# Gated token rows: scaled on VectorE and transposed with the identity, in place of a product with a diagonal of gates

### Which function is being tuned?

```python
x = attn_out.transpose(0, 2, 1, 3).reshape(1536, 512)     # B=2, S=768, H*D=512
logits = x @ w_gate + modality_bias[modality_id]          # 8 experts
e_idx = argmax(logits, axis=1)
gate_w = softmax(logits)[arange(N), e_idx]
for e in range(8):
    mask = e_idx == e
    h = maximum(x[mask] @ w1[e], 0.0)                     # 512 -> 1024
    out[mask] = gate_w[mask, None] * (h @ w2[e])          # 1024 -> 512
h = out @ w_in                                            # 512 -> 2048
y = (h * clip(h + 3.0, 0.0, 6.0) / 6.0) @ w_out           # 2048 -> 512
```

### Which lines change?

The diagonals are not built any more. The six gates of a batch, which stand in PSUM in sorted order, are copied to `gate_sorted`; VectorE multiplies each gathered tile in place by the gate of each row (a number per partition), and TensorE transposes the scaled tile with the identity. TensorE's wait for the gather and the diagonal becomes one wait for the scaled tile; the wait for the gather moves to VectorE.

```diff
-        diag = sb("diag", [P, NTB, P])
+        gate_sorted = sb("gate_sorted", [P, NTB])
...
-            def gate_diagonals(b):
-                wide = [P, NTB, P]
+            def sorted_gates(b):
                 dve.wait_ge(s_sid, 2 * b + 2)
-                dve.tensor_tensor(diag[:, :, :], ident.unsqueeze(1).to_broadcast(wide),
-                                  ps[:, BR, R_GATE:R_GATE + NTB].unsqueeze(2).to_broadcast(wide), ALU.mult)\
-                   .then_inc(s_diag, 1)
+                dve.tensor_copy(gate_sorted[:, :], ps[:, BR, R_GATE:R_GATE + NTB]).then_inc(s_sg, 1)
+                dve.wait_ge(s_sg, b + 1)
+
+            def gated_rows(t):
+                dve.wait_ge(s_srt[t % 4], 16 * (t // 4 + 1))
+                dve.tensor_scalar(rows[:, t % NTB, :], rows[:, t % NTB, :], gate_sorted[:, t % NTB:t % NTB + 1], None,
+                                  ALU.mult).then_inc(s_gr, 1)
...
-            gate_diagonals(0)
+            sorted_gates(0)
+            gated_rows(0)
+            gated_rows(1)
...
             w_lo_part(0, 0, 0)
             sorted_lo(0)
+            gated_rows(2)
             sorted_lo(1)
+            gated_rows(3)
             logit_rows(1)
             sorted_lo(2)
             sorted_lo(3)
+            gated_rows(4)
+            gated_rows(5)
             w_lo_part(0, 0, 1)
             w_lo_part(0, 1, 0)
 
             def slot(s, index=None):
                 for j in range(J1):
+                    if index == 1 and j < NTB:
+                        gated_rows(NTB + j)
...
                     if index == 0 and j == 7:
                         all_slots()
-                        gate_diagonals(1)
+                        sorted_gates(1)
...
             def sorted_transposes(t):
-                pe.wait_ge(s_diag, t // NTB + 1)
-                pe.wait_ge(s_srt[t % 4], 16 * (t // 4 + 1))
+                pe.wait_ge(s_gr, t + 1)
                 if t >= 2:
                     pe.wait_ge(s_xl, t - 1)
                 for c in range(KC):
-                    ins = pe.matmul(ps[:, TB + t % 2, c * P:(c + 1) * P], rows[:, t % NTB, c * P:(c + 1) * P],
-                                    diag[:, t % NTB, :], start=True, stop=True)
+                    ins = pe.transpose(ps[:, TB + t % 2, c * P:(c + 1) * P], rows[:, t % NTB, c * P:(c + 1) * P], ident)
                 ins.then_inc(s_st_t, 1)
```

More of the change, by code:

```diff
@@ L219, in build @@
         s_gp = sem("s_gp")
-        s_diag = sem("s_diag")
+        s_sg = sem("s_sg")
+        s_gr = sem("s_gr")
         s_first = sem("s_first")
```

### Where does the old version spend its time?

How to read it: one execution, slowest core, us unless ns; L and a number is a source line. 1 busy time by engine, 2 the same in 40 slices (tenths; PEclk the granted TensorE clock), 3 DMA queues, 4 the chain that set the end, 5 groups by cost and what they waited for, 6 DMA issues and landing times.

```text
span 499.0 us, 7949 instructions
## 1 busy us (share of the span) xinstructions
PE 484.2 (97%) x2973; PEld 417.6 (84%) x2976; DVE 249.4 (50%) x430; ACT 206.2 (41%) x340; POOL 51.4 (10%) x67
## 2 busy tenths in 40 slices
PE   7799999999999999999999999999999999999995
PEld 3587878998999999998888888888888888888883
DVE  6365966658544435436533444454334545543331
ACT  5345546225334425335433434443334444433331
POOL 2163360023000000000000000300000030000003
PEclk9999999999999999999999999999999999999999
DMA  7799879445343242422332222423322252310002
GB/s 226 125 328 302 268 245 353 171 143 155 122 137 110 86 169 85 149 103 85 123 128 88 84 85 84 170 96 123 117 88 84 84 169 84 107 63 3 0 0 85
DMA packets 48487, 65.19 MB, mean 131 GB/s; under 512 B 4802, under 2 KB 32579, under 8 KB 48451
## 3 DMA queue, kind: packets, MB, share of 16 engines
q1 hardware_dynamic: 39986, 54.87, 33.5%
q0 software_dynamic: 1920, 6.29, 3.7%
q10 hardware_dynamic: 6544, 3.54, 2.4%
HBM read 58.01 MB, written 6.29 MB: 129 GB/s over the span
## 4 chain that ended last, share of the span: by engine, by line
PE 89%; DVE 4%; DMA 2%; ACT 1%; SPq 1%; issue 1%; POOL 0%; ACTq 0%; DVEq 0%
PE ps L1103 13%; PE ps L1135 13%; PE ps L1105 13%; PE ps L1137 13%; PE ps L1104 13%; PE ps L1136 13%; PE ps L972 2%; PE ps L1073 2%; PE ps L1003 2%; PE ps L999 1%; PE ps L1064 1%; DMA w_raw<-in_moe_w 1%; PE ps L983 1%; PE ps L1017 1%; DMA row<-in_row 1%
## 5 line engine op out<-in xcount | busy, mean ns | idle before, releaser
L840 DVE TENSOR_TENSOR w_lo<-w_raw,w_hi 128x1024 fp32r<-128x1024 f32 x80 | 94.6, 1222 | 65.6 <-ACT w_hi L515 65.6
L1103 PE MATMUL ps<-x_hi,w_hi 128*128 128x512 f32 (+2 forms) x320 | 120.3, 376 | 1.9 <-DVE h_lo L870 1.1
L1105 PE MATMUL ps<-x_hi,w_lo 128*128 128x512 f32 (+2 forms) x320 | 119.2, 373 | 0.0
L1104 PE MATMUL ps<-x_lo,w_hi 128*128 128x512 f32 (+2 forms) x320 | 118.8, 371 | 0.0
L515 ACT ACTIVATE w_hi<-w_raw 128x1024 fp32r<-128x1024 f32 x80 | 80.5, 1052 | 53.1 <-PE ps L1137 50.9
L927 DVE SCALAR_TENSOR_TENSOR stage<-stage,ps 128x512 f32<-128x512 f32 x48 | 33.0, 687 | 101.2 <-ACT stage L605 100.2
L605 ACT ACTIVATE stage<-ps,half 128x512 f32<-128x512 f32 x48 | 33.1, 689 | 117.6 <-PE ps L1105 117.6
L1135 PE MATMUL ps<-w_hi,h_hi 128*128 128x512 f32 x192 | 75.9, 395 | 0.0
L1137 PE MATMUL ps<-w_hi,h_lo 128*128 128x512 f32 x192 | 75.4, 393 | 0.0
L1136 PE MATMUL ps<-w_lo,h_hi 128*128 128x512 f32 x192 | 74.7, 389 | 0.0
L1103 PEld LDWEIGHTS ps<-x_hi,w_hi 128*128 128x128 f32 x320 | 60.1, 188 | 10.5 <-issue 1.3
(11 more groups left out here) (141 smaller groups left out, 465.5 us busy)
## 6 DMA issues: line engine op xcount, KB each, us to landing
w_raw<-in_moe_w SPq DMA_DIRECT2D x32, 512.0 KB, 4.7
w_raw<-in_moe_w_in SPq DMA_DIRECT2D x24, 512.0 KB, 3.3
w_raw<-in_moe_w_out SPq DMA_DIRECT2D x24, 512.0 KB, 4.8
qk_in<-in_qk SPq DMA_DIRECT2D x16, 384.0 KB, 5.5
kv_in<-in_kv SPq DMA_DIRECT2D x15, 384.0 KB, 5.3
x_scratch<-stage ACTq DMA_DIRECT2D x16, 192.0 KB, 5.5
kv_in<-in_kv ACTq DMA_DIRECT2D x1, 384.0 KB, 3.9
mask<-powers SPq DMA_DIRECT2D x6, 64.0 KB, 4.6
```

Source lines behind the costliest of these rows:

```text
L840: dve.tensor_tensor(w_lo[p % 2][:, part, :], w_raw[p % 4][:, part, :], w_hi[p % 2][:, part, :].bitcast(F32), ALU.subtract).then_inc(s_wlo, 1)
L1103: pe.matmul(bank_out, sh_, mh_, start=(z == 0), stop=False)
L1104: pe.matmul(bank_out, sh_, ml_, start=False, stop=False)
L1105: ins = pe.matmul(bank_out, sl_, mh_, start=False, stop=(z == len(pairs) - 1))
```

### How long did it take before?

| what | value |
|---|---|
| time, median of 3 (lowest to highest) | 503.25 us (503.07 to 503.25) |
| the profiled execution: its own time / span | 500.86 / 499.0 us |
| TensorE matmul busy | 484.2 us (97%) |
| VectorE busy | 249.4 us (50%) |
| ScalarE busy | 206.2 us (41%) |
| GpSimd busy | 51.4 us (10%) |
| chain that ended last, TensorE / VectorE | 89% / 4% |
| mean granted TensorE clock | 0.996 |

### What did the forecast say?

TensorE was taken to bound the kernel where the change acts, except VectorE at the first slot's approach and the first two slots' boundary. The tile, approach and boundary terms summed to about -2.7 us: 500.5 us, range 499.4 to 501.9.

### Did it help?

Run time went down by 0.89%.

The changed kernel took 497.45 us (median of 5, 497.27 to 498.47), the kernel before 503.07 us beside it (median of 5, 501.20 to 503.25): ratio 0.9911, 95% interval 0.9893 to 0.9928. The two profiled executions differ by less: 500.86 us before, 497.27 us after, 3.6 us.

A forecast was written before the change was run, and what follows sets the result against it.

The forecast's parts named there:

- approach to the first slot: About 74 to 78.6 us, VectorE ending the wait: two scalings in series against shorter transposes, about -0.25 to +0.3 us.
- Seven tiles on TensorE's path: Seven of twelve changed tiles shorten TensorE's chain, each giving back 0.34 to 0.45 us, together 2.4 to 3.1 us.
- boundary of the first two slots: VectorE ends the wait: diagonal becomes a small copy, one scaling enters ahead of the residue of h, -0.3 to 0 us.
- The other scalings hidden behind TensorE: Eight of twelve VectorE scalings of 128x512 hide behind TensorE; each priced from half of 0.69 us up to 0.69 us.
- The way to the slower side: Transpose costs a product, scaling a diagonal; VectorE chains grow about 0.9 and 0.2 us: 504.4 us; slower by over 0.2%: 0.05.

### Why the prediction had the mechanism right and the time wrong

The main cause of the measured gain is that a float32 transpose of a 128x128 block holds TensorE half as long as a float32 product of the same block: a tile's four blocks take 0.44 us in the chain instead of 0.89 us, in four records instead of eight. With the transposes put in alone, the diagonals still built, the kernel took 497.91 us, a ratio of 0.9927 to the kernel before; with the scaling alone, the products kept, 501.91 us, a ratio of 1.0001. The forecast named this mechanism. What failed in it is first its starting point, 503.25 us, with which it put the spread between executions of the kernel before at nothing, and second the size of the gain, 2.7 us, where the traces show 3.6 us.

- **The time named: wrong mainly by its starting point.** The forecast took 2.7 us off 503.25 us. By the traces the change takes 3.6 us off (76.09 us become 72.52 us between the first `x_hi` of sorted rows and the end of the last tile's transposes). With 3.6 us it would have named 499.7 us, still 2 us above the measured 497.45 us. Those 2 us are the kernel before: its three times of 503.07 to 503.25 us were near the upper end of what it does, and its profiled execution, 500.86 us, already said so. Over 23 later executions it had a median of 501.57 us and a range of 500.52 to 503.91 us, and 4 of them took more than 503 us. 501.57 less 3.6 us is 498.0 us, near the 497.45 and 497.75 us that the changed kernel took in two sessions. So of the first comparison's 5.6 us about 2 us are the spread of the executions, and the rest is the change.
- **The size of the gain: 0.9 us short.** The forecast's terms, taken in their middles, add up to 2.9 us, not to the 2.7 us that it named. Of the rest about 0.4 us is the price of a tile, 0.1 us the approach to the first slot and 0.2 us the boundary and what lies beside it.
- **Seven tiles on TensorE's path: right, and sized too low.** The forecast was 0.34 to 0.45 us a tile, 2.4 to 3.1 us in all. Two transpose records in the chain (0.22 us) gave the right 0.11 us each. The other end took the busy time of a group of three transposes (8.8 us for 16 groups, 0.55 us) for four, and busy time includes the length of a last record beyond the start of its successor. The chain of the changed kernel shows 0.44 us for four, so 7 times 0.45 us is 3.15 us. The stretch with two of these tiles (the first slot) became 0.96 us shorter, that with five (the second slot, from the boundary on) 2.36 us. The Trainium skill, "TensorE: Matmul & The Clock Gate", section "Terms", calls the transpose mode four times faster for float32; 0.89 us against 0.44 us is a factor of two here.
- **The approach to the first slot (from the first high part of sorted rows to the first product of the slot, forecast -0.25 to +0.3 us): right.** It changed by -0.07 us (4.90 to 4.83 us), as the balance that was forecast of shorter transposes and two scalings in series. With the transposes alone it was 0.79 us shorter (4.11 us), since the 16 records of tiles 2 and 3 stood on the chain (2.04 us); the two scalings between the residues give 0.72 us of that back. This is where the scaling costs: with the products kept it made the approach 0.44 us longer.
- **The boundary of the first two slots (forecast -0.3 to 0 us): right in size, wrong on one tile.** It changed by -0.18 us. The forecast had the transposes of the first tile behind the boundary run while TensorE waits. In the changed kernel they wait for their tile's scaling, and both are on the chain (0.40 and 0.66 us), where the residue of `h` was (0.49 us). What VectorE saves on the diagonal (0.86 us against a copy of 0.15 us) is lost there for the most part: with the scaling and the old products the boundary and the stretch behind it together took 37.56 us against 37.47 us before, and with the transposes the scaling in place of the diagonal makes them 34.93 us against 35.19 us.
- **The other scalings hidden behind TensorE: right.** The first slot's stretch takes 32.79 us with the transposes alone and 32.76 us with the whole change, the second slot's 24.06 and 23.97 us, so the scalings in them cost nothing, and from the end of the last tile on the kernels take 349.2 us each. A scaling's 0.48 us lie within the estimate of half of 0.69 us to 0.69 us. The forecast counted eight hidden scalings; with two in the approach and one at the boundary nine of the twelve are left.
- **The way to the slower side** (a transpose as dear as a product, a scaling as dear as the diagonal, 504.4 us) did not come: neither price held.

What stays open: no execution of the kernel before that took 503 us was traced. That its extra time lies ahead of the first slot is shown on one of 503.36 us of the kernel with the scaling alone, which first reached the sorted rows 2 us later than the profiled kernel before and took 0.45 us longer from there on. Why the three times that the forecast started from all lay above 503 us is not known.

### What carries over to other kernels?

A float32 product with a diagonal looks free because it does a transpose and a scaling at once, but on the engine that bounds the kernel it cost twice the transpose: 0.89 us against 0.44 us a tile. Moving the scaling to an engine with slack costs nothing where other work hides that engine, and can cost at the few places where that engine ends the wait (0.4 us here in all, against 4.0 us that the transposes take off), so look at each place by itself. Before a gain is taken off a measured time, compare that time with the profiled execution's: here they differed by 2.4 us, more than half the gain. When start-up varies by 2 us, cut the traces at an event just ahead of the change and compare from there: 0.05 us became readable in a time that spreads over 3 us.

### What did the runs show of the hardware?

One short cast on VectorE took 3.61 us in the execution with the scaling alone, and 0.17 us in the other five traces. The timeline of that execution (start us, us, engine, line):

```profile
27.13 1.00 POOL L380 TENSOR_TENSOR qsT<-qk_in,powers 128x384 f32<-128x384 f32 x1 [9.09 <-issue]
27.28 3.61 DVE L664 CAST mod_f<-mod_bit 128x12 f32<-128x12 int32 x1
28.06 1.43 POOL L387 MEMSET x_hi<- 128x1600 f32 x1
29.43 1.43 POOL L388 MEMSET x_lo<- 128x1600 f32 x1
```

and that of the kernel before:

```profile
26.55 0.17 DVE L663 CAST mod_f<-mod_bit 128x12 f32<-128x12 int32 x1
...
27.45 1.09 POOL L379 TENSOR_TENSOR qsT<-qk_in,powers 128x384 f32<-128x384 f32 x1 [6.28 <-issue]
```

The long cast started 0.15 us after GpSimd's multiplication and ended at 30.89 us, 0.03 us after GpSimd's second memset (30.86 us); in the other five traces the short one had ended before that multiplication started (0.27 to 0.73 us before). The Trainium skill, "SBUF — State Buffer", section "Who interferes with whom", says that casts that use both of VectorE's SBUF ports and GpSimd's instructions exclude each other, and that the later one waits in full; the trace agrees, and here the wait lasted over three GpSimd instructions. That this cast used both ports is inferred from its duration, no row names them. The cast was on that execution's chain of waits with 3.62 us, ahead of the late first `x_hi` (75.75 us against 73.70 us): one way in which the start-up spreads, and not by the change, which acts some 40 us later. How much of the 2 us is due to it was not measured, and it is not the only way: with the transposes alone the first `x_hi` came 1.23 us later than in the kernel before, without a long cast.
